# Attention and two expert layers: three buffers for keys and queries, two for x, five held weight pieces, and a moved eighth of layer 2

### What does this kernel compute?

```python
scores = scale * np.matmul(q, k.transpose(0, 1, 3, 2))      # q, k, v: (4, 8, 576, 64)
mask_plain = (rel >= 0) & (rel < 32)
mask_dil = (rel >= 0) & (rel < 128) & (rel % 4 == 0)
attn = softmax(np.where(masks, scores, -1e9))
x = (attn @ v).reshape(2304, 512)
noisy = x @ w_gate + np.log1p(np.exp(x @ w_noise)) * noise
top2, top2_w = the two largest of 8, softmax over them
for e in range(8):                                          # 512 -> 1024 -> 512
    for k in range(2):
        out[mask] += top2_w[mask, k, None] * (np.maximum(x[mask] @ w1[e], 0.0) @ w2[e])
g = out @ w_gate2
return (g / (1 + np.exp(-g)) * (out @ w_val)) @ w_out       # 512 -> 1536 -> 512
```

### What was edited?

The buffers of keys and queries go from two to three, those of x from three to two, in an arena that grows to fit. The third keys and queries are loaded ahead of the values of tile 1, and later ones three tiles ahead. Five pieces of expert 1 are held in place of three, the gathers between them are divided anew, and the loads of the pieces that are not held are spread wider over the attention. One eighth of layer 2 of tile 0 moves from behind the turning of tile 2's x to behind that of tile 1's. Tile 2 leaves the loop, and its register loads come right behind layer 1 of tile 1.

```diff
-XB = 3
+XB = 2
+KB = 3
-        ARENA = 10964 + DC * QT - CB // 2 + TT * P // 2
+        ARENA = 10964 + DC * QT - CB // 2 + TT * P // 2 + PAIRS * (QT + P) - ROW
-        q_sb = [part(PAIRS * QT)... for _ in range(2)]
-        k_sb = [part(PAIRS * P)... for _ in range(2)]
+        q_sb = [part(PAIRS * QT)... for _ in range(KB)]
+        k_sb = [part(PAIRS * P)... for _ in range(KB)]
...
             load_v(0, 0)
+            load_k(2, 2)
+            load_q(2, 2)
             load_v(1, 1)
...
-                if exists(t) and exists(t + 2):
+                if exists(t) and exists(t + KB):
                     sp.wait_ge(scores, 2 * t + 2)
-                    load_k(t + 2, u)
-                    load_q(t + 2, u)
+                    load_k(t + KB, t % KB)
+                    load_q(t + KB, t % KB)
...
-                    if exists(t - 4):
-                        dve.wait_ge(x_out[(c - 1) % XB], 48 * (j3 + (c - 4) // XB + 1))
+                    if exists(t - 1 - XB):
+                        dve.wait_ge(x_out[(t - 1) % XB], 48 * ((t - 1 - XB) // XB + 1))
...
-            def layer1(t):
-                before = pe.value_load(tile_before[0:1, bass.ds(t, 1)], min_val=0, max_val=E - 1)
-                slot = pe.value_load(tile_slot[0:1, bass.ds(t, 1)], min_val=0, max_val=1)
+            def layer1(t, before=None, slot=None):
+                if before is None:
+                    before = pe.value_load(tile_before[0:1, bass.ds(t, 1)], min_val=0, max_val=E - 1)
+                    slot = pe.value_load(tile_slot[0:1, bass.ds(t, 1)], min_val=0, max_val=1)
...
             def expert_step(t, last=False):
                 layer1(t)
+                expert_rest(t, last)
+
+            def expert_rest(t, last=False):
                 slot = pe.value_load(tile_slot[0:1, bass.ds(t - 1, 1)], min_val=0, max_val=1)
...
             layer2_first(0, 6)
             turn_x(1)
+            layer2_first(6, 7)
             pe.wait_ge(r_tables, 1)
             layer1_second()
+            second_before = pe.value_load(tile_before[0:1, 2:3], min_val=0, max_val=E - 1)
+            second_slot = pe.value_load(tile_slot[0:1, 2:3], min_val=0, max_val=1)
             turn_h(1, 0)
             turn_x(2)
-            layer2_first(6, HC).then_inc(m_y, 1)
+            layer2_first(7, HC).then_inc(m_y, 1)
             turn_h(1, 1)
-            with pe.Fori(2, MT - 1) as t:
+            layer1(2, second_before, second_slot)
+            expert_rest(2)
+            with pe.Fori(3, MT - 1) as t:
                 expert_step(t)
...
-            HELD = 3
-            HELD_GATHERS = [4, 6, 12, AHEAD]
+            HELD = 5
+            HELD_GATHERS = [4, 5, 6, 9, 15, AHEAD]
...
-                    pool.wait_ge(scores, 2 * min(max(4, 11 * n // 6 - 1), TILES))
+                    pool.wait_ge(scores, 2 * min(max(4, 9 * n // 4 - 1), TILES))
```

More of the change, by code:

```diff
@@ L163, in later @@
             return rest[:, a:a + n]
-        q_sb = [part(PAIRS * QT).rearrange("p (a i) -> p a i", a=PAIRS) for _ in range(2)]
-        k_sb = [part(PAIRS * P).rearrange("p (a i) -> p a i", a=PAIRS) for _ in range(2)]
+        q_sb = [part(PAIRS * QT).rearrange("p (a i) -> p a i", a=PAIRS) for _ in range(KB)]
+        k_sb = [part(PAIRS * P).rearrange("p (a i) -> p a i", a=PAIRS) for _ in range(KB)]
         v_sb = [part(HEADS * VW).rearrange("p (h d) -> p h d", h=HEADS) for _ in range(VB)]
@@ L277, in build @@
         eye_copied = sem("eye_copied")
-        qk_in = [sem(f"qk_in{i}") for i in range(2)]
+        qk_in = [sem(f"qk_in{i}") for i in range(KB)]
         v_in = [sem(f"v_in{i}") for i in range(VB)]
@@ L372, in attention @@
             for t in range(TILES + 3):
-                step(t // 2, t % 2, t // XB, t % XB)
+                step(t // 2, t % 2, t // VB, t % VB)
         def exists(t):
@@ L552, in step @@
                 if exists(t):
-                    pe.wait_ge(qk_in[u], 32 * (j + 1))
+                    pe.wait_ge(qk_in[t % KB], 32 * (t // KB + 1))
                     if t == 2:
@@ L562, in step @@
                         rows = slice(HEAD * s, HEAD * (s + 1))
-                        mm = pe.matmul(score_bank(t, s)[0:QT, a * P:(a + 1) * P], q_sb[u][rows, a, :], k_sb[u][rows, a, :],
+                        mm = pe.matmul(score_bank(t, s)[0:QT, a * P:(a + 1) * P], q_sb[t % KB][rows, a, :], k_sb[t % KB][rows, a, :],
                                        start=True, stop=True)
@@ L595, in step @@
                     for i in range(DC):
-                        mm = pe.transpose(ps_xt[:, i * QT:(i + 1) * QT], x_sb[(c - 2) % XB][:, i * P:(i + 1) * P],
+                        mm = pe.transpose(ps_xt[:, i * QT:(i + 1) * QT], x_sb[(t - 2) % XB][:, i * P:(i + 1) * P],
                                           ident[0:QT, 0:QT])
@@ L1018, in step @@
                     best(early_columns)
-                if t == XB:
+                if t == 3:
                     dve.wait_ge(const_in, 16)
@@ L1036, in step @@
                     dve.wait_ge(nchain, 2 * t)
-                    if exists(t - 4):
-                        dve.wait_ge(x_out[(c - 1) % XB], 48 * (j3 + (c - 4) // XB + 1))
+                    if exists(t - 1 - XB):
+                        dve.wait_ge(x_out[(t - 1) % XB], 48 * ((t - 1 - XB) // XB + 1))
                     nc.vector.tensor_tensor(
-                        x_sb[(c - 1) % XB].rearrange("p (a s d) -> p s a d", a=PAIRS, s=2),
+                        x_sb[(t - 1) % XB].rearrange("p (a s d) -> p s a d", a=PAIRS, s=2),
                         o[:, :, :, 0:HEAD], rinv[:].unsqueeze(3).to_broadcast([QT, 2, PAIRS, HEAD]),
```

### What did one profiled run look like?

The page is one execution under the profiler, slowest core; times in us unless marked ns, Lnnn a source line. Parts: engine busy times, 40 slices in busy tenths (PEclk is TensorE's granted clock), DMA queues, the critical chain, the costliest instruction groups (busy, mean ns, idle before and its releaser), DMA issues.

```text
span 1109.9 us, 19323 instructions
## 1 busy us (share of the span) xinstructions
PE 1097.9 (99%) x6351; PEld 959.1 (86%) x6352; DVE 402.0 (36%) x1064; ACT 284.1 (26%) x626; POOL 477.4 (43%) x331
## 2 busy tenths in 40 slices
PE   9999899999999999999999999999999999999998
PEld 7888778888888888888888889999999999999998
DVE  6778722222222222222222243433322423324322
ACT  7887112211111221221121132221211211211212
POOL 3863364888858493939776258120100200200000
PEclk9999999999999999999999999999999999999999
DMA  8996288876524242434434224020110200200000
GB/s 282 309 304 206 77 286 285 260 247 192 153 92 146 72 143 77 146 89 138 132 112 134 86 61 129 1 86 1 39 47 0 85 0 0 85 0 0 29 1 29
DMA packets 59589, 126.50 MB, mean 114 GB/s; under 512 B 7616, under 2 KB 19584, under 8 KB 59552
## 3 DMA queue, kind: packets, MB, share of 16 engines
q0 software_dynamic: 18128, 63.71, 19.3%
q1 hardware_dynamic: 29472, 40.60, 10.8%
q10 hardware_dynamic: 11952, 21.70, 5.9%
HBM read 92.95 MB, written 33.03 MB: 114 GB/s over the span
## 4 chain that ended last, share of the span: by engine, by line
PE 95%; DVE 2%; DMA 1%; ACT 0%; issue 0%; SPq 0%; DVEq 0%
PE bank L676 15%; PE bank L677 14%; PE bank L678 14%; PE wide L833 5%; PE wide L834 5%; PE wide L832 5%; PE bank L833 4%; PE bank L834 4%; PE bank L832 4%; PE wide L867 3%; PE wide L869 3%; PE wide L868 3%; PE wide L618 2%; PE wide L772 2%; PE bank L563 2%; PE bank L869 2%
## 5 line engine op out<-in xcount | busy, mean ns | idle before, releaser
L1428 POOL TENSOR_TENSOR wts<-stage,cfs 128x1024 fp32r<-128x1024 f32 x82 | 156.1, 1904 | 107.3 <-PE bank L678 95.1
L1430 POOL TENSOR_TENSOR wts<-stage,wts 128x1024 fp32r<-128x1024 f32 x82 | 197.1, 2404 | 6.4
L1131 DVE TENSOR_TENSOR hid<-wide,hid 128x512 fp32r<-128x512 f32 x86 | 59.4, 691 | 253.7 <-ACT hid L1324 253.7
L676 PE MATMUL bank<-wts,hid 128*128 (+1 forms) x344 | 138.2, 402 | 0.0
L1528 POOL DMA_INDIRECT rest<-ysort,posi x36 | 34.3, 953 | 241.0 <-PE bank L815 231.3
L1324 ACT CAST hid<-wide 128x512 fp32r<-128x512 f32 x86 | 50.5, 587 | 332.6 <-PE wide L772 308.0
L677 PE MATMUL bank<-wts,hid 128*128 (+1 forms) x344 | 135.4, 394 | 0.0
L678 PE MATMUL bank<-wts,hid 128*128 (+1 forms) x344 | 134.9, 392 | 0.0
L676 PE MATMUL bank<-wts,xin 128*128 x328 | 131.6, 401 | 1.0 <-issue 1.0
L677 PE MATMUL bank<-wts,xin 128*128 x328 | 129.3, 394 | 0.0
L678 PE MATMUL bank<-wts,xin 128*128 x328 | 127.7, 389 | 0.0
(11 more groups left out here) (177 smaller groups left out, 1866.2 us busy)
## 6 DMA issues: line engine op xcount, KB each, us to landing
stage<-wexp POOLq DMA_DIRECT2D x64, 512.0 KB, 4.1
ysort<-rest ACTq DMA_DIRECT2D x42, 256.0 KB, 2.1
xsort<-rest SPq DMA_DIRECT2D x40, 256.0 KB, 2.6
rest<-xsort ACTq DMA_DIRECT2D x40, 256.0 KB, 2.8
stage<-wffn POOLq DMA_DIRECT2D x18, 512.0 KB, 3.9
arena<-vt SPq DMA_DIRECT2D x24, 260.0 KB, 4.8
arena<-kt SPq DMA_DIRECT2D x24, 256.0 KB, 3.7
out<-rest SPq DMA_DIRECT2D x18, 256.0 KB, 3.8
```

Source lines behind the costliest of these rows:

```text
L676: pe.matmul(dst, lhs[:, 0, c, :], w_hi_at, start=first, stop=False)
L1131: nc.vector.tensor_tensor(hT[:, 1, cs, :], wide[0][:, half, :].rearrange("p (c i) -> p c i", c=4), hT[:, 0, cs, :].bitcast(F32), ALU.subtr ...
L1428: nc.gpsimd.tensor_tensor(hi, stage[u][:], cvec(K_ONE, 1).to_broadcast([P, CH]), ALU.mult).then_inc(w_hi, 1)
L1430: nc.gpsimd.tensor_tensor(lo, stage[u][:], hi.bitcast(F32), ALU.subtract).then_inc(w_lo, 1)
```

### What were the times without the change?

| | us |
|---|---|
| median of 3 runs | 1116.07 (1115.63 to 1116.91) |
| profiled execution | 1111.89 |
| its span in the trace | 1109.9 |
| PE busy | 1097.9 (99%) |
| POOL busy | 477.4 (43%) |
| DVE busy | 402.0 (36%) |
| ACT busy | 284.1 (26%) |
| PE busy in 20 to 100 us (attention) | 79.18 of 80 |
| one pair of attention tiles (from the scores at 27.82 to those at 36.06) | 8.24 |

### What was expected?

The prediction took the tensor engine as the bound through attention and expert tiles, so only its few short waits could be won. Its terms, -0.8 + 0.2 - 0.6 + 0.3 = -0.9 us, gave 1115.2 us, range 1113.0 to 1117.0 us.

### Did it help?

Change in run time: +1.3%.

| | before | after |
|---|---|---|
| median, us | 1115.85 (1113.3 to 1116.91) | 1129.68 (1126.69 to 1135.14) |
| ratio to before | 1 | 1.013 (95%: 1.010 to 1.016) |
| profiled execution, us | 1111.89 | 1126.69 |
| its span | 1109.9 | 1124.6 |
| mean granted clock of PE | 1.0 | 0.993 |

The kernel is 1.3% slower.

What follows compares the result with a forecast made beforehand.

Steps and rivals of the forecast that it cites:

- I estimate that expert 2's pieces come 4 us later: Weights: two more held pieces behind the routing partly fill GpSimd's waits between gathers; expert 2 just fits, +0.3 us allowed.
- strongest way to be slower: GpSimd 8 us behind or more, tensor engine waiting 3 to 4 us for expert 2, x stores stalling: about 1119 us; chance 0.1.
- Two x buffers, +0.2 us: Attention: x stores land in a median 4.0 us, buffers return after about 8 us; +0.2 us for the shared queue.
- Keys and queries, -0.8 us: Attention: a third buffer starts each pair of transfers about 4 us earlier, removing both remaining query waits, -0.8 us.
- Around tiles 1 and 2, -0.6 us: Moved eighth fills the wait for x, -0.7 us; 0.2 us returns as a wait; register loads and loop shift, -0.1 us.

### Why was the prediction wrong?

The main cause of the 1.3% is that GpSimd finished the eighth piece of expert 2's weights too late. A piece is an eighth of an expert's weights, and GpSimd has to split it before it can be used; a held piece is one of expert 1 that it leaves until the routing is done. Expert 2's pieces stand in GpSimd's own order behind two more held ones, and the tensor engine, with nothing else to do, waited 9.7 us for the last of them at the first layer 2 of expert 2 and then ran its first matmuls at half clock, 1.7 us more: 11.4 of the 14.7 us in the trace. With the five held pieces alone in the kernel before, the time rose by 0.8% with a wait of 5.1 us; with the whole change but three held pieces, it was 0.2% above before, which can't be told from none; and with the whole change, but eight gathers (8.7 us of GpSimd's time) moved from before the need to behind it, it was at 1.0002 of before.

The ledger of the 9.7 us: the last piece of expert 2 ended 16.7 us later than before (273.46 against 256.74), 4.0 us of which GpSimd was late already at its second gather. The tensor engine came 2.9 us later to its need (264.02 against 261.11), and 4.4 us had been slack. That leaves 9.4 us, and the matmul started 0.3 us behind the end of the piece.

**The step that failed: "I estimate that expert 2's pieces come 4 us later", priced at 0.3 us.** The prediction had the need right (261.3 us; in the kernel before that layer's first matmul is at 261.11) and the last piece's end right (256.7), so the slack was seen: 4.4 us. Its error is the size of the lateness: it took it that two more pieces, 10.6 us of work, would mostly disappear in the waits of GpSimd between gathers and leave 4 us. These are the totals of those waits in the gather phase, before and after (line and releaser, total, times, longest):

```profile
POOL rest L1479 <- DMA xsort<-rest: 20.2, 10, 4.1
```

```profile
POOL rest L1491 <- DMA xsort<-rest: 21.9, 9, 9.0
```

The waits did not shrink. With the five held pieces alone, waits for stores and issue gaps were 24.6 us together (17.9 and 6.7), before 24.8 (20.2 and 4.6). In the kernel a gather waits for the store of the gather four before it (from tile 7 on), and a store starts only when its gather has landed. Work put between gathers delays gathers and stores alike, and here it added to the chain instead of filling its holes. With one more held piece the waits for stores were 20.4 us, and the 5.3 us of work came out as 6.4 us of lateness.

One hole even grew: in GpSimd's timeline after, the gather of tile 12 waited 9.04 us for the store of tile 8. In the sync engine's queue that store stands behind four writes of 448 KB into the spare rows, issued from 164.16 to 168.57:

```profile
169.83 0.95 POOL L1491 DMA_INDIRECT rest<-xrows,ids  x1 [0.30 <-issue]
179.82 0.95 POOL L1491 DMA_INDIRECT rest<-xrows,ids  x1 [9.04 <-DMA xsort<-rest]
```

```profile
164.16 4.41 SPq L495 DMA_DIRECT2D ysort<-cfs  x4
168.97 48.98 SPq L486 DMA_DIRECT2D xsort<-rest  x19
```

A wait of 8.3 to 9.1 us stands in all three kernels with five held pieces; in those with three or four the longest is 4.1 to 5.0 us. The four writes are in every kernel. What differs is the order: the kernel before, and the one with four held pieces, split a piece between the gathers of tiles 11 and 12 and waited 2.3 and 1.8 us there; with five, pieces stand ahead of the gathers of tiles 9 and 15 and none ahead of that of tile 12. Whether the order of the pieces, the writes or the transfers of the weights made the long wait was not tried, and neither was another order of five pieces.

From the second gather to expert 2's first piece the kernel before took 65.6 us; with one more held piece it took 72.0, with two more 76.0, and with the whole change 78.3. Two more pieces thus cost 10.4 us by themselves, about their whole work (5.3 us each, of which the splitting is 4.4), and 12.7 us in the whole change, not the 4 us of the estimate; and in place of 0.3 us the wait and the half clock behind it took 11.4 us. The durations are from single traces, and they spread: 65.6 to 69.3 us in the four kernels with three held pieces, 76.0 to 78.3 in the three with five. Even the ends that lie closest are 6.7 us apart.

**The other side.** The prediction's strongest way to be slower had this very mechanism, GpSimd 8 us behind or more, but gave it 3 to 4 us and a tenth of the chances. Behind a slack of 4.4 us every further microsecond of lateness is one of waiting, and the half clock comes on top, which the prediction left out: 1.7 us here, and about as much behind shorter waits. Behind the waits of 2.0 us (one more held piece) and 5.1 us (two more), the stretch of the trace with the wait grew by 3.9 and 7.3 us.

**Two x buffers, +0.2 us: too small.** The prediction set the median landing of the store, 4.0 us, against the 8 us until the buffer is used again. The median does not decide it: the 48 KB stores of x took 1.6 to 8.2 us to land in the trace before (8 to 110 us), and up to 7.4 us in the trace after. In the changed kernel the vector engine waited four times, 3.3 us in all, once 2.47 us, and PE 1.4 us behind that one:

```profile
23.36 0.69 DVE L1051 TENSOR_TENSOR arena<-wide,rinv 96x512 f32<-96x512 f32 x1 [2.47 <-DMA xrows<-arena]
...
24.10 0.55 PE L599 MATMUL bank<-cfs,arena 96*128 96x96 f32 x4 [1.36 <-DVE arena L1051]
```

From the scores of tile 2 to the last x the trace shows 97.0 to 97.7 us in the four kernels with three x buffers, 98.6 to 99.1 us in the three with two x buffers and three for keys and queries, and 101.3 us in the one with two of each. Two x buffers so cost 1 to 2 us even beside the third key and query buffer. The cleanest pair differs in nothing but the x buffers, both with two key and query buffers: 97.2 us with three of them, 101.3 with two. This is one trace of each.

**Keys and queries, -0.8 us: the mechanism was right.** The wait for a query transfer fell from 0.8 to 0.2 us, so 0.6 us were won. It did not pay for the x buffers that it was traded for.

**Around tiles 1 and 2, -0.6 us: not shown.** The prediction put an eighth of layer 2, three matmuls, into the 1.0 us that the tensor engine waited for the leading half of x, and took the register loads to cost less in their new place. The wait is gone after, but an issue gap stands in its place. The first matmul of layer 1 of tile 2 has a larger one as well, 0.77 us in place of 0.43:

```profile
141.11 0.50 PE L730 MATMUL bank<-wts,xin 128*128 x1 [0.36 <-issue]
...
149.35 0.49 PE L679 MATMUL bank<-wts,xin 128*128 x1 [0.77 <-issue]
```

From the second gather to the turning in tile 2 the changed kernel took 21.95 us and the one before 22.37, 0.4 us less; but the five kernels with the move took 21.9 to 23.2 us there and the three without it 22.3 to 24.3. The other 0.8 us that the trace after wins, one tile further on, can't be put down to the move: the stretch from 161.19 to 169.82 took 8.63 us where the kernel before took 9.44, but with only five or only four held pieces, both with the loop as before, it took 8.62 as well. With the move alone the kernel took 0.9986 of before, 0.9957 to 1.0015, which is no difference that can be told. What PE gained in that trace it waited for later: the wait is 9.7 us there and 5.1 us with only the five held pieces, because PE came 2.3 us earlier to its need and GpSimd 2.3 us later to expert 2, both counted from the second gather.

**The start.** The scores of tile 2 came 2.5 us later than before. It is tempting to put this on the third keys and queries, which are sent ahead. But with four held pieces and nothing else changed, the start as in the kernel before, they came at 12.46 us, and with two key and query buffers at 12.95, against 12.90 in the changed kernel and 10.38 in the one before. Two other kernels that send the third keys and queries ahead had them at 11.29 and 11.39. So the 2.5 us can't be put down to a part of the change; the trace before is simply one with an early start. The remaining 0.5 us up to the second gather are in the routing, where the granted clock after was 0.57 between 116 and 120 us and 1.00 before; in the seven other traces the stretch from the last x to the second gather is 23.7 to 23.8 us, and 24.2 in this one.

### What carries over to other kernels?

An engine that is 43% busy can still hold the next critical delivery: what counts is its own order of work up to the instant of the need, so take the last instruction of each delivery, the first instruction that needs it, and the slack between them, and move nothing larger than the slack ahead of it. Do not count waits inside a chain of gathers and stores as room: here work put between the links delayed the links by its whole length. For a buffer that comes up again sooner, compare its reuse time with the longest landing that the trace shows (8.2 us here), not with the median (4.0).

### What did the runs show of the hardware?

The 9.7 us of idle time cost more than themselves: the granted clock went to 0.50, the lower of PE's two levels (1.2 GHz), and six matmuls after it came about 0.43 us apart where they come 0.23 us apart at 2.4 GHz. Behind a wait of 2.0 us it was lower too: with four held pieces the stretches from 264 to 268 and from 268 to 272 us had 0.70 and 0.87. The Trainium skill, "TensorE: Matmul & The Clock Gate", Part 1, names two states of the gate, half and full rate, and calls the throttled one the default. The rows agree on the two rates, with 0.50 from 268 to 276 us and 1.00 before 264 us in the changed kernel; what the default is they can't show.

The scores of tile 2 began at 10.38, 10.76, 12.46 and 12.48 us in four kernels whose start is the same. A difference of that size in the first 15 us of two traces says nothing of a change.
